# Order of GpSimd's and ScalarE's work in the first two pairs of the second dense layer

### Which function is being tuned?

```python
def _moe_ref(x, w_in, w_out, s, b):          # 512 -> 2048 -> 512
    h = x @ w_in
    r = np.maximum(h, 0.0)
    return (s * (r * r) + b) @ w_out

def _moe2_ref(x, w_in, w_out, g_ln):         # 512 -> 1024 -> 512
    h = x @ w_in
    h_max = np.max(h, axis=-1, keepdims=True)
    e = np.exp(h - h_max)
    sm = e / (np.sum(e, axis=-1, keepdims=True) + 1e-09)
    solu = h * sm
    mu = np.mean(solu, axis=-1, keepdims=True)
    var = np.mean((solu - mu) ** 2, axis=-1, keepdims=True)
    ln = (solu - mu) / np.sqrt(var + 1e-06) * g_ln
    return ln @ w_out
```

### What was edited?

On GpSimd the power of tile 0 moves ahead of the scaling of weight rows 4 and 5; the scaling of rows 6 and 7 moves behind the power of tile 1; and the sums of the third pair move behind the last cut of the weights. On ScalarE the rounding of the first pair's sums moves from the end of step 14 of the first layer's last chunk to step 13, ahead of one high part of the crossed weights; in the second pair `keep_joined` moves ahead of the rounding of rows 4 and 5, `turned_high(0)` ahead of rows 6 and 7, and the rounding of the third pair's sums behind both exponentials. `round_sums` gets the wait for its buffer that `round_y` has.

```diff
--- before.py
+++ after.py
@@ -1619,13 +1619,13 @@
 
         prepare(1)
         cut_vout(range(STAGED))
+        power(0)
         scale_vout(range(STAGED, FT - 2))
-        sum_rows(2)
-        power(0)
-        scale_vout(range(FT - 2, FT))
         cut_vout(range(STAGED, FT - 2))
         power(1)
+        scale_vout(range(FT - 2, FT))
         cut_vout(range(FT - 2, FT))
+        sum_rows(2)
         cut_lows(pool, 2)
         cut_sums(2)
         for p in range(1, PAIRS):
@@ -1800,6 +1800,7 @@
             act.activation(y[:, HI, A22:S1, :], block(b, 1), ACT.Copy).then_inc(y_hi_done, 1)
 
         def round_sums(p):
+            y_is_free(act, p)
             act.wait_ge(sum_made, SUMS * (p + 1))
             act.activation(y_of[p % 2][:, HI, S1:BLOCKS, :], summed[:, :, :], ACT.Copy).then_inc(s_hi_done, 1)
 
@@ -1853,10 +1854,10 @@
             if f == 12:
                 high_crossed(1, TOP)
             if f == 13:
+                round_sums(0)
                 high_crossed(1, BOTTOM)
             if f == 14:
                 round_y(0)
-                round_sums(0)
 
         def begin():
             keep_first(0)
@@ -1870,14 +1871,14 @@
         def pairs():
             keep_first(1)
             round_y(2)
+            keep_joined(1)
             round_vout(range(STAGED, FT - 2))
-            keep_joined(1)
-            round_sums(2)
+            turned_high(0)
             round_vout(range(FT - 2, FT))
-            turned_high(0)
             exponentials(2)
             turned_high(1)
             exponentials(3)
+            round_sums(2)
             copy_result(0)
             copy_result(1)
             for p in range(2, PAIRS):
```

### What does the profiler show before the change?

The page is one execution under the profiler, slowest core; times in us unless marked ns, Lnnn a source line. Parts: engine busy times, 40 slices in busy tenths (PEclk is TensorE's granted clock), DMA queues, the critical chain, the costliest instruction groups (busy, mean ns, idle before and its releaser), DMA issues.

```text
span 861.7 us, 13126 instructions
## 1 busy us (share of the span) xinstructions
PE 845.2 (98%) x4912; PEld 747.3 (87%) x4912; DVE 514.5 (60%) x1052; ACT 339.9 (39%) x607; POOL 340.5 (40%) x452
## 2 busy tenths in 40 slices
PE   8999999999999999999999999999999899999998
PEld 7899999999888888888888889999998688888886
DVE  7766666566538865433443344345777887777763
ACT  6666656555432223222322232223345333333322
POOL 5665656565569993000000000002349743344300
PEclk9999999999999999999999999999999899999999
DMA  8665766665403332000000000000111000000001
GB/s 149 144 146 126 157 133 148 143 138 113 118 20 103 105 104 62 1 0 1 1 1 0 1 1 1 1 1 1 50 48 47 16 25 25 25 19 19 25 25 49
DMA packets 86365, 49.35 MB, mean 57 GB/s; under 512 B 65056, under 2 KB 73248, under 8 KB 86304
## 3 DMA queue, kind: packets, MB, share of 16 engines
q1 hardware_dynamic: 83760, 47.94, 23.0%
q10 hardware_dynamic: 2544, 0.59, 0.4%
HBM read 27.28 MB, written 4.72 MB: 37 GB/s over the span
## 4 chain that ended last, share of the span: by engine, by line
PE 83%; DVE 7%; POOL 4%; issue 4%; ACT 1%; ACTq 1%; DMA 0%; POOLq 0%
PE ps_h L1256 7%; PE ps_h L1258 7%; PE ps_h L1257 7%; PE ps_y L1271 7%; PE ps_y L1273 7%; PE ps_y L1272 7%; PE ps_v L650 7%; PE ps_s L565 4%; PE ps_r L1721 4%; PE ps_r L1720 4%; PE ps_r L1719 4%; PE ps_hid L1654 3%; PE ps_hid L1656 3%; PE ps_hid L1655 3%; DVE spent L967 3%
## 5 line engine op out<-in xcount | busy, mean ns | idle before, releaser
L1373 DVE TENSOR_TENSOR xT<-xT 128x512 f32<-128x512 f32 (+1 forms) x80 | 63.7, 796 | 126.2 <-ACT xT L1331 126.1
L1273 PE MATMUL ps_y<-g_hi,wout 128*128 128x512 f32 (+1 forms) x320 | 117.5, 367 | 0.0
L1272 PE MATMUL ps_y<-g_lo,wout 128*128 128x512 f32 (+1 forms) x320 | 117.5, 367 | 0.0
L1271 PE MATMUL ps_y<-g_hi,wout 128*128 128x512 f32 (+1 forms) x320 | 117.4, 367 | 0.0
L1557 POOL TENSOR_TENSOR win<-stage,win 128x512 fp32r<-128x512 f32 x2 | 2.6, 1298 | 281.7 <-ACT win L1788 281.7
L650 PE MATMUL ps_v<-v_raw,pT 128*128 128x65 f32 (+1 forms) x960 | 107.6, 254 | 1.2 <-DVE t_loc L1065 1.2
L650 PEld LDWEIGHTS ps_v<-v_raw,pT 128*128 128x128 f32 (+1 forms) x960 | 101.3, 173 | 6.9 <-issue 4.7
L967 DVE CUSTOM_DVE_ANT_0 spent<-ps_s,mask 128x576 f32<-128x576 f32 (+4 forms) x160 | 81.6, 540 | 42.4 <-PE ps_s L565 41.7
L1256 PE MATMUL ps_h<-x_hi,win 128*128 128x512 f32 (+1 forms) x280 | 103.0, 368 | 0.0
L1258 PE MATMUL ps_h<-x_hi,win 128*128 128x512 f32 (+1 forms) x280 | 102.8, 367 | 0.0
L1257 PE MATMUL ps_h<-x_lo,win 128*128 128x512 f32 (+1 forms) x280 | 102.8, 367 | 0.0
(11 more groups left out here) (211 smaller groups left out, 1807.5 us busy)
## 6 DMA issues: line engine op xcount, KB each, us to landing
stacked<-cut SPq DMA_DIRECT2D x56, 288.0 KB, 5.1
out<-res SPq DMA_DIRECT2D x18, 256.0 KB, 2.0
v_raw<-in_v SPq DMA_DIRECT2D x32, 128.0 KB, 3.3
stage<-in_moe_w_in SPq DMA_DIRECT2D x16, 256.0 KB, 2.7
stage<-in_moe_w_out SPq DMA_DIRECT2D x16, 256.0 KB, 2.6
k_raw<-in_k SPq DMA_DIRECT2D x28, 128.0 KB, 2.6
q_raw<-in_q SPq DMA_DIRECT2D x28, 128.0 KB, 3.6
stage<-in_moe_w_in SPq DMA_DIRECT2D x4, 512.0 KB, 3.5
```

The lines of the kernel that those rows point to most:

```text
L1271: pe.matmul(out, wout[:, f, HI, w], g_hi[:, r, 0:n], start=(f == 0), stop=False)
L1272: pe.matmul(out, wout[:, f, HI, w], g_lo[:, r, 0:n], start=False, stop=False)
L1273: ins = pe.matmul(out, wout[:, f, LO, w], g_hi[:, r, 0:n], start=False, stop=(f == FT - 1))
L1373: dve.tensor_tensor(r, r, r, ALU.mult).then_inc(square_done, 1)
```

### How long did it take before?

| what | before |
|---|---|
| time, median of 3 runs (lowest to highest) | 863.11 us (862.96 to 863.19) |
| the profiled execution: its time, its span | 863.67 us, 861.7 us |
| busy in the span: TensorE, VectorE, ScalarE, GpSimd | 98%, 60%, 39%, 40% |
| mean granted clock of TensorE, share of full | 0.996 |
| TensorE reaches the first pair | 646.61 us |
| VectorE's low part of the first pair's blocks (L1641, L1644) | 645.36 to 646.39 us |
| TensorE reaches the first `turn` of the second pair | about 668.4 us |
| start to start of TensorE's 512-column matmuls | 0.43 us from 674 to 677.5 us, 0.23 us before and after |
| the other squares of 128x384 on VectorE (L1373) in this stretch | 0.55 us |
| VectorE's normalisation of the third tile ends, TensorE starts to turn it | 690.78 us, 691.45 us |

### What did the forecast say?

TensorE was taken to bound the kernel, dense but for waits of 0.93 and 3.58 us. Terms: 6.1 - 1.0 - 1.2 = 3.9 us faster, 859.2 us, 8 times in 10 between 857.5 and 861.9 us.

### Did it help?

The kernel needs nearly the same time, 0.27% less.

| what | before | after |
|---|---|---|
| time, median of 11 runs each | 863.31 us (862.93 to 864.25) | 860.84 us (860.25 to 861.98) |
| ratio | | 0.9973, 95% interval 0.9963 to 0.9982 |
| the profiled execution: its time, its span, its mean granted clock | 863.67 us, 861.7 us, 0.996 | 860.25 us, 858.0 us, 1.0 |

The account below looks back on a forecast made before the run.

Parts of the forecast that it names:

- Tile 0's variance would be raised to its power early, and the second pair's first turn be on time: Second pair's start: with the power first, normalisation ends near 667.9 us, before TensorE comes to the turn at 668.4 us.
- TensorE would wait about 1 us at the third tile's turn: Third tile's turn: VectorE, nearly dense, moves up by only some 4.3 us, so TensorE waits for it about 1 us.
- Rounding the first pair's sums one step sooner, in step 13, would make TensorE start the first pair 2.2 us late, a net loss of 1.2 us: First pair: crossed weights and blocks slip by 1 us; TensorE starts 2.2 us late, net loss 1.2 us after 0.93 us.
- the collision of the two cuts: Before the first pair: GpSimd's 2.38 us cut of the sums now meets VectorE's cut of the crossed weights.
- The wait and its slow tail go: 6.1 us: Second pair's first turn: the 3.58 us wait goes, with slow turn and matmuls behind it, an estimated 2.5 us more.
- its sentence on a slower kernel: Low clock at first pair, 2.5 us; third pair's products wait some 2.5 us: 864.5 us; slower by over 0.2%: 0.04.

### Why was the prediction right in direction and too large by a half?

The forecast was 3.9 us faster, 859.2 us, within 857.5 to 861.9 us. Measured: 2.5 us faster, 863.31 to 860.84 us.

**Main cause of the gain.** On GpSimd the third pair's sums, 2.9 us of work, stood between the variance of tile 0 and its power, and TensorE waited 3.58 us for the first turn of the second pair. With only these sums and their rounding moved to the end of the stretch, the kernel took 861.14 us against 863.18 us, and this wait fell to 0.24 us. The other moves of the second pair bring 1.7 us more: with all of them and the rounding of the first pair's sums left in step 14, the kernel took 859.42 us. They were not timed one by one. The move of that rounding to step 13 gives 1.4 us of it back.

**Tile 0's variance would be raised to its power early, and the second pair's first turn be on time: right.** The normalisation ended at 668.86 us, and the turn started at 669.78 us with no wait. The prediction named the power's place; it is the sums that mattered. With the power put back behind the scaling and the sums last, the time was the same within the uncertainty (860.75 us). With the power first and the sums left, the wait moved to the first output product, 1.78 us, and the kernel took 861.89 us against 863.33 us.

**TensorE would wait about 1 us at the third tile's turn: right in size, by luck.** It was 0.93 us. The reason given was that VectorE, nearly dense up to there, moves up by less than TensorE. It did, but because of a collision that the prediction did not have: an operation of 0.16 us took 1.73 us beside GpSimd's cut of the third pair's sums, which the late sums had brought to this place. Without these 1.57 us, an estimate from the trace, the third tile would have been normalised at about 686.0 us, before TensorE came for it at 686.71 us. The same operation took 1.71 us in the variant of 859.42 us, where the wait was 1.3 us. No run took away this collision alone, so what it costs in time is not shown.

**Rounding the first pair's sums one step sooner, in step 13, would make TensorE start the first pair 2.2 us late, a net loss of 1.2 us: right, but not a price that stands by itself.** The wait was 2.14 us. With GpSimd's cut of these sums held back, VectorE's cut of the crossed weights took 1.23 us instead of 2.58 us and the wait fell to 0.61 us, so the collision of the two cuts, which the prediction had, made most of it. Inside the change the move cost 1.4 us (859.42 to 860.84 us). In the kernel before, the same move alone gained 1.2 us (862.18 against 863.33 us): the next wait was long enough to swallow the delay and in the trace shrank from 3.58 to 0.75 us, with the full clock behind it; part of this is that the matmuls of the first pair ran slow in this execution. At full clock on both sides 0.8 us of that gain remain, whose place is not shown.

**The step that failed: "The wait and its slow tail go: 6.1 us", with 2.5 us of it for the tail.** The tail is the matmuls at half rate behind the wait of 3.58 us. The sum counted the tail of one trace as a part of every execution, and at the full length that it has on TensorE. The runs of the kernel before show both to be too much. Of 39 executions of it with the clock on record, 7 have a mean granted clock of 1.0, and they took 862.63 to 862.90 us, median 862.82 us. In 10 it is 0.996, as in the profiled one, and they took 863.58 to 864.06 us, median 863.88 us. So the executions with the whole tail are 1.1 us longer, not 2.5 us. The traces show why it is less. In the kernel before, the third tile's normalisation ended 0.67 us before TensorE came for it. With only the rounding of the first pair's sums moved, the second pair's first turn started at 672.21 us, as before (672.16 us), but at full clock. TensorE then came to the third tile's turn about 1.5 us sooner and had to wait there for VectorE. First the kernel before, then this variant:

```profile
691.45 1.03 PE L1705 MATMUL ps_n<-ident,expo 128*128 128x128 f32 x8
```

```profile
690.62 1.09 PE L1705 MATMUL ps_n<-ident,expo 128*128 128x128 f32 x8 [0.69 <-DVE expo L1970]
```

The turn starts only 0.83 us sooner. Against the median of all 39 executions, the tail is worth 863.30 - 862.82 = 0.5 us.

**The low clock came to the other wait.** The prediction had a low clock behind the new wait of 2.14 us only in its sentence on a slower kernel. Of the 11 executions of the change, 8 have a mean clock of 0.999 or 1.0 and a median of 860.69 us; 3 have 0.997 or 0.998 and took 861.64 to 861.98 us. The trace of the variant with the power behind the scaling, with the same 2.14 us wait, shows matmuls every 0.43 us for about 3 us behind it. With the rounding back in step 14 and the wait gone, the five executions lay within 0.37 us.

That the two traces differ by 3.7 us, close to the forecast, is no proof of the sum: idle time of 4.51 us became 3.07 us, and the rest is the tail, in one trace and not in the other; the trace after is also the fastest of its 11 executions. Compared at full clock, the change brings 862.82 - 860.69 = 2.1 us. With the tail at 0.5 us instead of 2.5 us the sum of the prediction would have been 1.9 us, and 2.5 us were measured. The 0.6 us between them stay open, since no execution of the kernel before at full clock was traced.

### What carries over to other kernels?

On an engine that executes in order, look for large work with a late deadline that stands ahead of a small step on the critical path, and move the large work, together with the steps that depend on it on the other engines; moving only the small step let the next one wait. Then look at what the large work meets at its new place: here it held up an operation of another engine. Price a move in the order in which it will run: the same move gained 1.2 us where a later wait swallowed its delay, and cost 1.4 us where that wait had gone. Before a stretch at the lower clock goes into a sum, look at how many executions have it and at how much slack the other engines leave behind it.

### What did the runs show of the hardware?

- An operation of VectorE with two inputs in SBUF that started during GpSimd's subtraction of 128x1024 (2.4 us, also two inputs in SBUF) did not end before it: 2.58 us instead of 1.23 us, and 1.73 us instead of 0.16 us for one column, when 1.72 us of the subtraction were left. With the GpSimd instruction held back, the long operation took 1.23 us. GpSimd's two scalings that met VectorE's operations right behind this subtraction took 2.82 us instead of 1.37 us.
- The granted clock fell behind waits of 1.78 and 2.14 us, but not each time. In the three kernels whose traces have the wait of 2.14 us (2.13 us in one), the mean clock is 0.998 or less in 10 of 31 executions; in the three whose traces have no wait above 1.3 us, it is 0.999 or 1.0 in all 20. In the traces where it fell behind 1.78 or 2.14 us it did so about 1.3 us after TensorE had started again and stayed low for about 3 us; behind the wait of 3.58 us TensorE was slow from its first turn on. Behind waits of 0.24 to 1.3 us no trace shows it.
- A mean granted clock of 0.996 over 862 us, which is about 3.4 us of full clock, went with 1.1 us of time. In the variant with tile 0's power first, the 7 executions with a clock of 0.998 or 0.997 (median 861.75 us) were not slower than the 4 at 1.0 (861.89 to 862.56 us): a reason that fits, but is not shown, is that faster matmuls would only have waited longer at the third tile's turn, where TensorE waited 0.3 us for VectorE in spite of them.
